# Up sums taken from tile 0's blocks, vector work moved to odd blocks, and all seven low parts of x on VectorE

## The chip, the core and the metric

One of the cores of a Trainium2 chip runs the whole program. The metric is the time of one execution on the device in microseconds, lower is better. TensorE (PE) multiplies, VectorE (DVE), ScalarE (ACT) and GpSimd (POOL) work on vectors, and SyncE (SP) issues every DMA. Each engine runs its own list of instructions in order and waits at semaphores.

## What is computed

Attention within chunks of 64 tokens, then two gated feed-forward layers, the second one behind an RMS norm (the reference, cut):

```
batch, n_heads, seq, head_dim = (8, 8, 576, 64)        # chunks of 64
scores = scale * (q_c @ k_c.T);  scores -= max(scores)
attn = exp(scores);  attn = attn / (sum(attn) + 1e-09);  out = attn @ v_c
x = out as (4608 tokens, 512)
x = (silu(x @ w_gate) * (x @ w_val)) @ w_out           # layer 0, d_ff 1536
xn = x / sqrt(mean(x * x) + 1e-06) * rms_g
x = (silu(xn @ w_gate2) * (xn @ w_val2)) @ w_out2      # layer 1
```

## The kernel before

**Split products.** Every float32 product runs on TensorE as three passes, high by high, high by low and low by high. The high part of an operand is a copy to the type fp32r, always made by ScalarE; the low part is the operand minus its high part, made by VectorE or GpSimd (`split_..._hi` and `split_..._lo` in the code). The low halves are what the engines wait for most.

**Tiles.** The 4608 tokens are nine tiles of 512. Tile 0 goes alone, straight: twelve steps f, one for each 128 columns of d_ff, in front of everything for layer 0 and at the very end for layer 1. The other eight tiles go in four pairs per layer. A pair is handled as a 2x2 block matrix by a scheme with seven products in place of eight (the names 11, S1, S2, 12, S3, S4, 22). One block n is one step of 128 columns of d_ff for a pair: seven up products (six matmuls of 512 columns each) and, 16 products later, seven down products (three matmuls each), interleaved on TensorE. With 8 pairs (q = 0 to 3 in layer 0, 4 to 7 in layer 1) of twelve blocks there are 96 blocks. Position i = 0 to 6 in a block is the index of its up product, and the lists of all engines are written as loops over (n, i). The work on h, which is shared by two blocks, falls due in even blocks only: `h_s1`, `h_s2`, `h_12` and four or five low parts.

**x.** At the end of a pair the next pair's x is prepared: four sums by GpSimd (`x_sum`), seven high parts by ScalarE (`split_x_hi`, L1111) and seven low parts (`split_x_lo`), of which VectorE makes 0, 2, 4, 5 (L868) and GpSimd 1, 3, 6 (L1380), each of 128x1024 elements. TensorE's up product j of the next pair needs low part j.

**Weights.** The scheme needs sums of the weight blocks beside the blocks. They are made on the way and written to DRAM (wu_kept, wd_kept), from where the blocks load them. A piece k of the list `PREP` is loaded from the inputs (`load_prep`), summed by GpSimd (`sum_prep`, L1340, four subtractions of 128x128), split by ScalarE (L1103) and by VectorE (even k, L866) or GpSimd (odd k, L1359), and stored (`store_prep`, two DMAs of 256 KB where it is a sum). There are four buffers in a ring. Layer 0 has 24 up pieces and 12 down pieces; 17 of these 36 pieces are made beside tile 0's steps, 19 in the first blocks, and the 72 of layer 1 in two pieces per block over the pairs 1 to 4. Tile 0 itself loads the raw blocks to ow_raw (`load_odd_up`), splits them to ow and stores these.

**Attention and norms.** Tile 0's steps and the blocks 1 to 8 of pairs 0 to 2 each take one unit of attention (128 tokens) along: `center` and `divide` on VectorE, `soft_exp`, `turn` and `keep_x` on ScalarE. Pairs 3 to 7 load x of layer 1 and norm it instead: seven operations of GpSimd (`square`), one `sq_high`, `sq_low`, two matmuls, a root, four reciprocals (`invert`) and four scalings (`normalize`) for each of two tiles, placed by `NORM_AT` = (10, 37), a position counted in products from the start of the pair.

**Order.** In a step of tile 0 the list of ScalarE is: silu, the softmax of the next unit, the high half of h, the high halves of the prep pieces, `keep_x` of the unit before, the high half of the next ow. TensorE's scores of a unit wait for `keep_x` (xraw_done) two units back.

## Time and profile before

| | us |
|---|---|
| median of 3 executions | 1758.36 |
| lowest and highest | 1755.55, 1759.67 |
| the profiled execution | 1759.37 |
| its span in the profile | 1757.6 |
| TensorE busy | 1686.9 (96%) |
| VectorE busy | 1252.5 (71%) |
| GpSimd busy | 979.0 (56%) |
| ScalarE busy | 868.1 (49%) |

TensorE is the engine to read: it is at work nearly all the time, so the profile is read for the places where it isn't, and for the engine that stands in front of it there. The matmuls overlap, and a row shows each with some 0.39 us while they start 0.227 us apart; times between starts are the ones to use. A mean share of an engine over the whole span says little, since its work comes in bursts that are tied to a position in the block.

### The profile page before, as it was taken

The numbers are of one execution on the slowest core, as the hardware profiler recorded it, in microseconds if no ns is written. First come the engines' busy times: TensorE is split into PE (matmuls) and PEld (weight loads), VectorE is DVE, ScalarE is ACT, GpSimd is POOL, SyncE is SP. The second block draws the span as 40 slices with busy tenths as digits, with TensorE's granted clock in tenths as the row PEclk, the third lists the DMA queues.
The fourth block names the chain that finished last, engine by engine and source line by source line (L and its number), as shares of the span: only waits on it lengthen the run. The fifth ranks groups of instructions, "written<-read, shape, count | busy, mean of one in ns | idle before, by whom it ended". The sixth has DMA issues, their size and how long they took to land.

```text
span 1757.6 us, 26808 instructions
## 1 busy us (share of the span) xinstructions
PE 1686.9 (96%) x9379; PEld 1359.2 (77%) x9379; DVE 1252.5 (71%) x1680; ACT 868.1 (49%) x1435; POOL 979.0 (56%) x826
## 2 busy tenths in 40 slices
PE   7897999999999999999999999999999999999999
PEld 5676777777777778777877777787878787888787
DVE  5455677777768777778887878777877787766711
ACT  5664566547555667544544544443444344434311
POOL 3547666755458355776678676655565556533200
PEclk9998999999999999999999999999999999999999
DMA  7989899689987998789878987675567556655662
GB/s 281 353 314 322 297 321 299 223 283 333 304 265 241 328 299 285 245 309 316 269 243 299 330 282 236 221 252 189 189 222 252 188 189 207 242 189 189 232 228 85
DMA packets 265189, 454.76 MB, mean 259 GB/s; under 512 B 14560, under 2 KB 125152, under 8 KB 263904
## 3 DMA queue, kind: packets, MB, share of 16 engines
q1 hardware_dynamic: 265056, 453.04, 75.6%
q8 instruction: 76, 1.25, 0.3%
q14 instruction: 57, 0.47, 0.1%
...
## 4 chain that ended last, share of the span: by engine, by line
PE 54%; DVE 15%; issue 7%; DMA 2%; POOL 1%; SPq 0%; ACT 0%; DVEq 0%
PE up_b L682 13%; PE up_e L682 9%; PE up_a L682 8%; PE dn_b L713 7%; PE dn_e L713 5%; PE dn_a L713 5%; DVE acc L930 4%; DVE h_lo L914 4%; PE up_e L723 2%; DVE h_sum L898 2%; PE up_a L723 2%; DMA prep_raw<-wu_in 1%; DVE xraw L945 1%; DVE x_lo L871 1%; DVE kp L939 1%
## 5 line engine op out<-in xcount | busy, mean ns | idle before, releaser
L682 PE MATMUL up_b<-x_hi,wu 128*128 128x512 f32 x1152 | 404.0, 391 | 2.8 <-DVE h_even L881 2.0
L682 PE MATMUL up_e<-x_hi,wu 128*128 128x512 f32 x768 | 275.4, 399 | 2.0 <-POOL x_lo L1383 2.0
L682 PE MATMUL up_a<-x_hi,wu 128*128 128x512 f32 x768 | 267.7, 389 | 0.8 <-DMA wu<-wu_kept 0.8
L682 PEld LDWEIGHTS up_b<-x_hi,wu 128*128 128x128 f32 x1152 | 216.3, 188 | 53.1 <-DVE h_even L881 5.0
L713 PE MATMUL dn_b<-h_hi,wd 128*128 128x512 f32 x576 | 226.3, 393 | 6.8 <-DVE h_lo L914 6.5
L930 DVE TENSOR_TENSOR acc<-dn_b,acc 128x512 f32<-128x512 f32 x256 | 175.1, 684 | 72.2 <-PE dn_b L713 71.5
L682 PE MATMUL up_b<-x_lo,wu 128*128 128x512 f32 x576 | 224.5, 390 | 0.0
L1407 POOL TENSOR_TENSOR h_lo<-h_even,h_hi 128x512 fp32r<-128x512 f32 x48 | 65.0, 1353 | 262.7 <-ACT h_hi L1180 262.7
L930 DVE TENSOR_TENSOR acc<-dn_e,acc 128x512 f32<-128x512 f32 x176 | 120.3, 684 | 120.5 <-PE dn_e L713 120.4
L1388 POOL TENSOR_TENSOR h_even<-gate,h_even 128x512 f32<-128x512 f32 x96 | 140.0, 1467 | 74.0 <-DVE h_even L886 59.8
L682 PEld LDWEIGHTS up_e<-x_hi,wu 128*128 128x128 f32 x768 | 144.6, 188 | 35.0 <-issue 2.4
L713 PE MATMUL dn_e<-h_hi,wd 128*128 128x512 f32 x384 | 152.2, 396 | 18.9 <-DVE h_lo L914 18.6
L682 PEld LDWEIGHTS up_a<-x_hi,wu 128*128 128x128 f32 x768 | 144.1, 188 | 31.2 <-DMA wu<-wu_kept 1.2
L914 DVE TENSOR_TENSOR h_lo<-h_sum,h_hi 128x512 fp32r<-128x512 f32 x144 | 160.2, 1139 | 1.3 <-POOL h_sum L1401 1.3
L1163 ACT ACTIVATE gate<-up_b 128x512 f32<-128x512 f32 x96 | 57.4, 597 | 196.8 <-PE up_b L682 196.1
L682 PE MATMUL up_e<-x_lo,wu 128*128 128x512 f32 x384 | 150.3, 391 | 0.0
L1180 ACT ACTIVATE h_hi<-h_sum 128x512 fp32r<-128x512 f32 x192 | 120.3, 626 | 60.8 <-DVE h_sum L898 52.2
L713 PE MATMUL dn_a<-h_hi,wd 128*128 128x512 f32 x384 | 149.4, 389 | 0.0
L682 PE MATMUL up_a<-x_lo,wu 128*128 128x512 f32 x384 | 149.4, 389 | 0.0
L713 PEld LDWEIGHTS dn_b<-h_hi,wd 128*128 128x128 f32 x576 | 108.4, 188 | 35.7 <-issue 9.7
L1109 ACT ACTIVATE prep<-prep_raw 128x512 fp32r<-128x512 f32 x108 | 66.4, 626 | 127.6 <-POOL prep_raw L1352 79.6
L682 PEld LDWEIGHTS up_b<-x_lo,wu 128*128 128x128 f32 x576 | 108.3, 188 | 22.2
...
## 6 DMA issues: line engine op xcount, KB each, us to landing
...
```

Of the source, the lines that this page charges most:

```text
L682: mm = pe.matmul(up_ps[BANK_OF[i]][:, :], wu[:, slot, c, wp, W_AT[i], :], (x_hi, x_lo)[xp][:, i, c, :], start=OPENS[i] and c == 0 and z == ...
L713: mm = pe.matmul(dn_ps[BANK_OF[j]][:, :], wd[:, slot, wp, W_AT[j], :], (h_hi, h_lo)[hp][:, j, :], start=OPENS[j] and z == 0, stop=z == 2, ...
L723: mm = pe.matmul(to[:, :], ow[:, slot, k % 2, wp, BLOCK_AT[of], :], (x_hi, x_lo)[xp][:, xi, k % 2, :], start=k == 0 and z == 0, stop=k == ...
L871: dve.tensor_tensor(x_lo[:, j, :, :], of, x_hi[:, j, :, :].bitcast(fp32), ALU.subtract).then_inc(x_lo_dve, 1)
L898: dve.tensor_tensor(h_sum[:, 1, :], h_buf(2 * g, 0), h_buf(2 * g + 1, 0), ALU.add).then_inc(h_sum_dve, 1)
L914: dve.tensor_tensor(h_lo[:, j, :], of, h_hi[:, j, :].bitcast(fp32), ALU.subtract).then_inc(h_lo_dve, 1)
L930: dve.tensor_tensor(to, dn_ps[of][:, :], to, ALU.add).then_inc(acc_done, 1)
L1109: act.activation(hi, raw, ACT.Copy).then_inc(prep_hi, 1)
L1163: act.activation(gate[:, t, :], up_ps[t][:, :], ACT.Silu).then_inc(silu_done, 1)
L1180: act.activation(h_hi[:, j, :], of, ACT.Copy).then_inc(h_hi_done, 1)
L1388: pool.tensor_tensor(h_buf(n, t), gate[:, t, :], h_buf(n, t), ALU.mult).then_inc(h_pool, 1)
L1407: pool.tensor_tensor(h_lo[:, j, :], of, h_hi[:, j, :].bitcast(fp32), ALU.subtract).then_inc(h_lo_pool, 1)
```

## The change

1. `X_LO_DVE` and `X_LO_POOL` go. All seven low parts of x are made by VectorE: 0 to 5 in the last block of the pair before, 6 in block 0. ScalarE's high parts are moved by a position to suit.
2. The low part of h named 22 goes from VectorE to GpSimd, at position 4 of an even block.
3. All 24 up pieces of layer 0 are summed beside tile 0, from ow_raw in place of an own load: `sum_odd_up(f)` makes both pieces of a step with four operations of 128x2x128, one step ahead. `split_up_lo` overwrites ow_raw and so waits for these sums. Only the 12 down pieces are left for the first blocks of pair 0.
4. Layer 1's pieces go in four per two blocks: loads in an even block, the low parts in the odd one behind it.
5. `NORM_AT` becomes `NORM_STEPS`, a table with a place for each operation: reciprocals and scalings of the two tiles fall in blocks 5 and 9.
6. In the attention blocks `divide` comes ahead of the low part of S4. SP's list takes the loads of q, k and v ahead of the stores.

```diff
-NORM_AT = (10, 37)
-X_LO_DVE = (0, 2, 4, 5)
-X_LO_POOL = (1, 3, 6)
+NORM_STEPS = {
+    "square": (((1, 3), (1, 5), (2, 3), (2, 4), (2, 5), (3, 1), (3, 1)), ((6, 2), (6, 3), (6, 4), (6, 5), (6, 5), (7, 1), (7, 1))),
+    "high": (((3, 3),), ((7, 3),)), "low": (((3, 5),), ((7, 5),)), "sum": (((4, 2),), ((8, 2),)), "root": (((4, 6),), ((8, 6),)),
+    "invert": (((5, 1), (5, 2), (5, 2), (5, 3)), ((9, 1), (9, 2), (9, 2), (9, 2))),
+    "normalize": (((5, 4), (5, 5), (5, 6), (5, 6)), ((9, 3), (9, 4), (9, 5), (9, 5))),
+}
-H_LO_DVE = {"S1": 1, "S2": 2, "12": 3, "S4": 4, "22": 5}
-H_LO_POOL = {"11": 1, "S3": 2}
+H_LO_DVE = {"S1": 1, "S2": 2, "12": 3, "S4": 4}
+H_LO_POOL = {"11": 1, "S3": 2, "22": 3}
...
-PREP_LOAD, PREP_SUM, PREP_HI, PREP_LO, PREP_STORE = (2, 2), (None, 8), (5, 10), (6, 11), (7, 12)
...
+            at = ((1, None, 6, 8, 10), (1, 5, 7, 9, 11), (2, None, 8, 9, 11), (2, 8, 9, 10, 12))[nth]
...
             def split_up_lo(f):
                 slot = f % ODD_RING
                 dve.wait_ge(wu_hi, f + 1)
+                dve.wait_ge(prep_sums, PREP_SUMS[2 * f])
...
-                    if (q, f) == (0, 0) and i in (0, 3):
-                        split_x_lo(0, 4 + i // 3)
-                    if f == FC - 1 and q < ALL_PAIRS - 1 and i in (1, 3, 5, 6):
-                        split_x_lo(q + 1, X_LO_DVE[i // 2])
+                    for j in {0: (3,), 1: (4,), 2: (5,), 3: (6,)}.get(i, ()) if n == 0 else ():
+                        split_x_lo(0, j)
+                    for j in {1: (0,), 2: (1,), 3: (2, 3), 4: (4,), 5: (5,)}.get(i, ()) if f == FC - 1 and q < ALL_PAIRS - 1 else ():
+                        split_x_lo(q + 1, j)
+                    if f == 0 and q and i == 3:
+                        split_x_lo(q, 6)
...
             def save_u2(n):
                 act.wait_ge(up_done, 7 * n + 3)
+                if n % 2 and n > 1:
+                    act.wait_ge(h_lo_pool, 3 * (n // 2))
...
+            def sum_odd_up(f):
+                slot, b = f % ODD_RING, 2 * f % PREP_RING
+                of = lambda name: ow_raw[:, slot, :, 1, BLOCK_AT[name], :]
+                to = lambda name: prep_raw[:, b:b + 2, 1, BLOCK_AT[name], :]
+                pool.wait_ge(ow_loaded[slot], 16 * (f // ODD_RING + 1))
+                for k in (2 * f, 2 * f + 1):
+                    if k >= PREP_RING:
+                        pool.wait_ge(prep_stored[k % PREP_RING], PREP_STORED[k - PREP_RING])
+                pool.tensor_tensor(to("11"), of("12"), of("11"), ALU.subtract).then_inc(prep_sums, 2)
...
-                if f:
-                    for k in ODD_PREP_AT[f - 1]:
-                        if k % 2:
-                            split_prep_lo(k)
-                for k in ODD_PREP_AT[f]:
-                    sum_prep(k)
+                if f == 0:
+                    split_prep_lo(1)
                 if f % 2 == 0 and f:
                     split_down_lo(f // 2)
-                for nth in {9: (1, 2), 10: (3, 4)}.get(f, ()):
+                if f + 1 < FC:
+                    split_prep_lo(2 * f + 3)
+                if f + 2 < FC:
+                    sum_odd_up(f + 2)
+                for nth in {10: (1, 2), 11: (3, 4)}.get(f, ()):
                     x_sum(0, nth)
-                if f == FC - 1:
-                    split_x_lo(0, 1)
```

What moves on VectorE, from the last block of pair 1 (q = 1, f = 11) into block 0 of pair 2; x_lo is a low part of x, acc the gathering of a down product, h_odd the sums val2 and val1, h_sum the first sum of h. Before:

```order
L871 TENSOR_TENSOR x_lo<-xraw,x_hi 128x1024
L930 TENSOR_TENSOR acc<-dn_e,acc 128x512
L871 TENSOR_TENSOR x_lo<-qv1,x_hi 128x1024
L881 TENSOR_TENSOR h_odd<-up_b,h_odd 128x512
L930 TENSOR_TENSOR acc<-dn_b,acc 128x512
L886 TENSOR_TENSOR h_odd<-up_e,h_odd 128x512
L930 TENSOR_TENSOR acc<-dn_a,acc 128x512
L871 TENSOR_TENSOR x_lo<-xraw,x_hi 128x1024
L930 TENSOR_TENSOR acc<-dn_b,acc 128x512
L871 TENSOR_TENSOR x_lo<-kp2,x_hi 128x1024
L898 TENSOR_TENSOR h_sum<-h_even,h_odd 128x512
```

and now, in the same place:

```order
L872 TENSOR_TENSOR x_lo<-xraw,x_hi 128x1024
L872 TENSOR_TENSOR x_lo<-qv0,x_hi 128x1024
L931 TENSOR_TENSOR acc<-dn_e,acc 128x512
L872 TENSOR_TENSOR x_lo<-qv1,x_hi 128x1024
L872 TENSOR_TENSOR x_lo<-xraw,x_hi 128x1024
L882 TENSOR_TENSOR h_odd<-up_b,h_odd 128x512
L931 TENSOR_TENSOR acc<-dn_b,acc 128x512
L872 TENSOR_TENSOR x_lo<-xraw,x_hi 128x1024
L887 TENSOR_TENSOR h_odd<-up_e,h_odd 128x512
L931 TENSOR_TENSOR acc<-dn_a,acc 128x512
L872 TENSOR_TENSOR x_lo<-kp2,x_hi 128x1024
L931 TENSOR_TENSOR acc<-dn_b,acc 128x512
```

Six low parts stand in the block in place of four, two of them ahead of val2 (h_odd from up_b), and none directly in front of h_sum.

GpSimd in tile 0's steps 1 and 2 (L1331 and L1340 are the low half of ow, L1359 and L1383 that of a piece). Before:

```order
L1331 TENSOR_TENSOR ow<-ow_raw,ow 128x512
L1359 TENSOR_TENSOR prep<-prep_raw,prep 128x512
L1346 TENSOR_TENSOR prep_raw<-prep_raw 128x128
L1348 TENSOR_TENSOR prep_raw<-prep_raw 128x128
L1350 TENSOR_TENSOR prep_raw<-prep_raw 128x128
L1352 TENSOR_TENSOR prep_raw<-prep_raw 128x128
L1337 TENSOR_TENSOR wd<-wd_raw,wd 128x512
L1331 TENSOR_TENSOR ow<-ow_raw,ow 128x512
```

and now:

```order
L1340 TENSOR_TENSOR ow<-ow_raw,ow 128x512
L1383 TENSOR_TENSOR prep<-prep_raw,prep 128x512
L1371 TENSOR_TENSOR prep_raw<-ow_raw 128x2x128
L1372 TENSOR_TENSOR prep_raw<-ow_raw 128x2x128
L1374 TENSOR_TENSOR prep_raw<-ow_raw,prep_raw 128x2x128
L1376 TENSOR_TENSOR prep_raw<-ow_raw,prep_raw 128x2x128
L1340 TENSOR_TENSOR ow<-ow_raw,ow 128x512
L1346 TENSOR_TENSOR wd<-wd_raw,wd 128x512
```

The sums of a step are four wide operations on ow_raw, and the low half of ow comes directly behind the sums that read what it overwrites.

VectorE in block 5 of pair 3 and the start of block 6 (kp1 holds the row sums). Before, the reciprocals and scalings stood in block 4, among the work on h:

```order
L939 RECIPROCAL kp1<-kp1 128x128
L914 TENSOR_TENSOR h_lo<-h_odd,h_hi 128x512
L945 SCALAR_TENSOR_TENSOR xraw<-xraw,rms_g,kp1 128x512
L930 TENSOR_TENSOR acc<-dn_e,acc 128x512
L945 SCALAR_TENSOR_TENSOR xraw<-xraw,rms_g,kp1 128x512
L881 TENSOR_TENSOR h_even<-up_b,h_even 128x512
L930 TENSOR_TENSOR acc<-dn_b,acc 128x512
L945 SCALAR_TENSOR_TENSOR xraw<-xraw,rms_g,kp1 128x512
L886 TENSOR_TENSOR h_even<-up_e,h_even 128x512
```

and now:

```order
L940 RECIPROCAL kp1<-kp1 128x128
L882 TENSOR_TENSOR h_odd<-up_b,h_odd 128x512
L931 TENSOR_TENSOR acc<-dn_b,acc 128x512
L946 SCALAR_TENSOR_TENSOR xraw<-xraw,rms_g,kp1 128x512
L887 TENSOR_TENSOR h_odd<-up_e,h_odd 128x512
L931 TENSOR_TENSOR acc<-dn_a,acc 128x512
L946 SCALAR_TENSOR_TENSOR xraw<-xraw,rms_g,kp1 128x512
L931 TENSOR_TENSOR acc<-dn_b,acc 128x512
L946 SCALAR_TENSOR_TENSOR xraw<-xraw,rms_g,kp1 128x512 x2
L899 TENSOR_TENSOR h_sum<-h_even,h_odd 128x512
```

The last two scalings stand in front of the next even block's first sum of h.

## Rows read from the trace of the kernel before

**Rows 1.** Windows by stage: us; busy PE, PEld, DVE, ACT, POOL; clock, DMA share, GB/s.
```profile
33.50:132.20 98.70, 87.00 (x801) 67.75 (x799) 53.52 (x96) 61.15 (x93) 46.24 (x62) 0.95 0.94 331
132.20:166.30 34.10, 27.24 (x117) 22.00 (x111) 15.22 (x15) 14.03 (x21) 27.20 (x26) 0.90 0.91 324
166.30:356.40 190.10, 184.20 (x1266) 147.02 (x1265) 142.19 (x201) 115.69 (x195) 132.04 (x134) 0.99 0.86 289
356.40:554.40 198.00, 192.60 (x1302) 153.79 (x1301) 148.98 (x222) 115.89 (x197) 111.57 (x95) 0.99 0.84 283
554.40:748.60 194.20, 190.89 (x1301) 152.62 (x1300) 148.20 (x222) 115.88 (x196) 110.79 (x95) 1.00 0.85 287
748.60:934.20 185.60, 176.68 (x761) 141.32 (x761) 150.36 (x177) 89.30 (x150) 136.65 (x114) 1.00 0.85 286
934.20:1117.30 183.10, 175.52 (x761) 141.54 (x760) 148.27 (x175) 87.71 (x146) 131.85 (x105) 1.00 0.81 273
1117.30:1641.90 524.60, 520.11 (x2277) 425.81 (x2277) 395.75 (x489) 230.56 (x379) 266.93 (x177) 1.00 0.62 212
```

**Rows 2.** Timeline of PE, starts of blocks: start, us, engine, line, operation.
```profile
424.01 0.39 PE L682 MATMUL up_a<-x_hi,wu 128*128 128x512 f32 x1
...
440.46 0.39 PE L682 MATMUL up_a<-x_hi,wu 128*128 128x512 f32 x1
...
1146.49 0.39 PE L682 MATMUL up_a<-x_hi,wu 128*128 128x512 f32 x1
...
1160.77 0.39 PE L682 MATMUL up_a<-x_hi,wu 128*128 128x512 f32 x1
```

**Rows 3.** Timeline of PE, tile 0 and a transpose: in brackets the wait.
```profile
33.51 0.39 PE L723 MATMUL up_a<-x_hi,ow 128*128 128x512 f32 x1
...
43.73 0.50 PE L723 MATMUL up_a<-x_hi,ow 128*128 128x512 f32 x1
...
76.83 0.24 PE L608 MATMUL att<-early_sets 64*64 64x64 f32 x1 [3.88 <-ACT xraw L1089]
...
155.69 0.76 PE L723 MATMUL up_a<-x_hi,ow 128*128 128x512 f32 x1 [6.86 <-POOL ow L1331]
...
476.41 0.66 PE L624 MATMUL att<-ident,q 128*128 128x128 f32 x4 [0.33 <-DVE q L839]
```

**Rows 4.** Timeline of POOL, tile 0's step 3.
```profile
71.41 0.46 POOL L1346 TENSOR_TENSOR prep_raw<-prep_raw 128x128 f32<-128x128 f32 x1 [8.73 <-DMA prep_raw<-wu_in]
```

**Rows 5.** Timeline of ACT, the same step.
```profile
76.05 0.36 ACT L1089 ACTIVATE xraw<-att 128x256 f32<-128x256 f32 x1
```

**Rows 6.** DMA from 33.5 to 132.2 us: in 40 slices, and in all.
```profile
GB/s 286 281 400 320 334 376 397 407 391 357 354 271 370 391 257 393 400 407 392 206 355 295 335 404 354 333 398 402 399 218 352 315 282 401 393 398 396 201 13 0
DMA packets 20187, 32.66 MB, mean 331 GB/s; under 512 B 1488, under 2 KB 7120, under 8 KB 20176
```

**Rows 7.** Timeline of DVE, an odd block and an even one.
```profile
1140.57 0.69 DVE L930 TENSOR_TENSOR acc<-dn_e,acc 128x512 f32<-128x512 f32 x1 [3.39 <-PE dn_e L713]
...
1211.49 2.57 DVE L914 TENSOR_TENSOR h_lo<-h_sum,h_hi 128x512 fp32r<-128x512 f32 x2
```

**Rows 8.** Groups by line and form: count | busy us, mean ns | idle before.
```profile
L875 DVE TENSOR_TENSOR x_lo<-xraw,x_hi 128x1024 fp32r<-128x1024 f32 x2 | 2.4, 1218 | 0.0
...
L871 DVE TENSOR_TENSOR x_lo<-qv,x_hi 128x1024 fp32r<-128x1024 f32 x8 | 21.1, 2638 | 0.0
...
L945 DVE SCALAR_TENSOR_TENSOR xraw<-xraw,rms_g,kp 128x512 f32<-128x512 f32 x36 | 42.5, 1181 | 0.0
...
L1383 POOL TENSOR_TENSOR x_lo<-xraw,x_hi 128x1024 fp32r<-128x1024 f32 x16 | 44.3, 2768 | 4.4 <-ACT x_hi L1125 4.4
```

**Rows 9.** Timeline of DVE, into pair 2.
```profile
551.46 0.68 DVE L881 TENSOR_TENSOR h_odd<-up_b,h_odd 128x512 f32<-128x512 f32 x1
552.06 0.68 DVE L930 TENSOR_TENSOR acc<-dn_b,acc 128x512 f32<-128x512 f32 x1
...
558.30 1.78 DVE L898 TENSOR_TENSOR h_sum<-h_even,h_odd 128x512 f32<-128x512 f32 x1
```

189 lines of the change are left out of this document (93 added, 96 removed).

## The prediction

> **What bounds the kernel now.** I read the windows by stage first, then the starts of blocks on TensorE, then the rows in front of each late start. TensorE is busy for 96% of its span of 1757.6 us, so what can be won is the time in which it has nothing to run. An undisturbed block without attention takes 1160.77 - 1146.49 = 14.28 us; one with a unit of attention takes 440.46 - 424.01 = 16.45, so a unit costs 2.17 [rows 2]. A tile pair is twelve blocks: 12 x 14.28 = 171.4 us bare, and 188.7 with its eight units. Against that stand the windows [rows 1]. Tile pair 0 took 190.1, and its own floor is 180.5, as its first 16 down steps of 0.68 (10.9) are missing and tile 0's last down step (2.7) is added: 9.6 us lost. Pairs 1 and 2 took 198.0 and 194.2: 9.3 and 5.5 lost. Pairs 3 and 4 took 185.6 and 183.1; with about 1 us for two row sums each they lost 13.2 and 10.7. The 36 blocks of pairs 5 to 7 took 524.6 against 514.1 and 2.5 of row sums: 8.0. Together 56 us in the 96 blocks.
>
> Tile 0 ahead of them loses more in less time. One of its steps with a unit takes 43.73 - 33.51 = 10.2 us when nothing is late [rows 3], and one without takes 8.2 (36 matmuls at 0.227). Eight of 10.3 and three of 8.2 make 107, and the windows from 33.5 to 166.3 hold 98.7 + 34.1 = 132.8 us [rows 1]: 26 lost. Tile 0 of layer 1 behind the pairs has no late work that the edit touches.
>
> **Why tile 0 waits.** The chain can be read off four engines in order of time. GpSimd waited 8.73 us for the load of prep_raw and began its sums at 71.41 [rows 4]. ScalarE stood all that time in front of the split of these pieces, and behind it in its queue was the copy of xraw, which began at 76.05 [rows 5]. TensorE could start the next scores at 76.83 only, 3.88 us late, and the same happens at every second step; the largest hole is 6.86 us at 155.69, on the low half of ow from GpSimd [rows 3]. The edit takes this chain apart: the up sums are made from ow_raw, which is in SBUF for tile 0 anyway, a whole step ahead of ScalarE's split, and in the GpSimd queue split_up_lo stands ahead of x_sum. Waits of that kind should go whole.
>
> **What tile 0 pays instead.** The DMA traffic. From 33.5 to 132.2 it moved 32.66 MB, 4.08 MB for each of eight steps [rows 6]. Per step the new kernel moves half a MB of ow in, 1 MB of ow out, 0.75 MB of q, k and v, 0.25 in and 0.5 out of wd, and two pieces of two stores of 256 KB, 4 MB or 4.19 million bytes in all: seventeen prep loads of 256 KB go, and seven more pieces of 512 KB are stored (24 for 17). So the traffic doesn't shrink. At 357 GB/s, the 32.66 MB over the 91.5 us to 125, where it ran without a pause, a step takes 11.7 us; at the 400 of its best slices it takes 10.5. A store that is late reaches TensorE by the ring only: sum_odd_up(f+2) needs the stores of pieces 2f and 2f+1, which are issued about a step earlier, and its result is wanted some 6 us after it is due, so part of the lag is absorbed. I take 11.2 us a step, 89.6 for eight instead of 98.7 (ends 84 and 94), a saving of 9. The last three steps and the start of block 0 took 34.1; with the hole of 6.86 gone and traffic that is lighter by q, k and v I take 28 (ends 26 and 33), a saving of 6. The sums themselves: a 128x128 sum takes 0.46 us [rows 4], four wide ones of 128x2x128 perhaps 0.75 each, between that and a 128x512 one, so 3 us per step of GpSimd, which had long idle gaps here. They come once before step 0, ahead of the low half of ow that TensorE needs at 24.3: 1 us lost (0 to 3). Tile 0: 9 + 6 - 1 = 14 us saved, bounds 3 and 24.
>
> By the Trainium skill (HBM Reference, Specifications) the share of one core of HBM is about 358 GB/s, and a core that streams alone measures well above it, about 425. The trace holds both: 357 on average here and single slices near 400. By the first figure a step would take 11.7 us and tile 0 would save some 10.
>
> **Where the blocks wait, and what is moved there.** VectorE is the engine that is late, and only in even blocks: there the sums of h and their low parts are due, while in an odd block it idles, 3.39 us before one gather [rows 7]. Its work and GpSimd's slow each other: an x_lo of 128x1024 takes 1.22 us when GpSimd is silent, and 2.64 on average where the two meet most; GpSimd needs 2.77 [rows 8].
>
> The start of a pair. At pair 2, GpSimd was still at x_lo when the block began, its product for h_odd came behind it, and VectorE, with an x_lo of its own, began h_sum at 558.30 [rows 9], 3.9 us into the block of 554.4 [rows 1]. TensorE lost 1.8 us to it at pairs 2, 3 and 4, 4.8 at pair 1 and 0.6 at pairs 5 to 7. With x_lo off GpSimd the product is free at about 14 us of the block before. VectorE has eight PSUM operations, 0.6 from start to start [rows 9] (4.8), and six x_lo of 1.22 (7.3) in that block, 12.1 of its 14.3 us; the seventh comes later. It should reach h_sum 2.4 us into the block, 1.5 earlier than now. Saving 7, bounds 2 and 10. The place to watch is the block before: two x_lo now stand ahead of val2. The second can't start before TensorE's fourth product and its split (about 8.7 us in), and val2 is due at 12.2: it comes at 11.9 if the x_lo takes 1.22, and 1 us late per pair if it takes 2.6.
>
> The transposes of attention waited 0.33 us for VectorE's divide [rows 3], and the block ran 0.5 longer, in about ten blocks; the divide now comes before the low part of S4, and that of 22 has left the engine. Saving 4, bounds 2 and 5.
>
> Preparation and norms. Now two pieces are split per block at its end and in even blocks too; afterwards four per two blocks, all vector work on them in the odd one. The reciprocals (0.94) and the scalings (1.18 on average [rows 8]) of one half stood in blocks 4 and 8 of the pair, among the h work; they are now in blocks 5 and 9. Read block by block as in rows 2, the stretches from block 2 to block 9 lose 9.4 us in pair 3, 7.9 in pair 4 and 3 in pairs 5 to 7. The new place isn't free: in block 5 VectorE has 4.8 us of PSUM work, 3.6 of reciprocals and 4.2 of scalings, two scalings behind the last gather, so it enters block 6 about 1.3 us late, where the margin before TensorE waits is 0.5 to 1.9 (in the block that begins at 1205.74 the first low part ends at 1212.8 [rows 7], and TensorE takes it at 1213.2). I leave 0.5 us for each of five pairs, and 5 us for GpSimd's squares, which now stand in block 2 and 6. Of 20 us, 13 come back; bounds 5 and 18.
>
> The low part of 22 goes to GpSimd: 48 of 1.4 to 1.7 us, in place of 24 x_lo of 2.8, so that engine's total is as before; its result is wanted 4 steps later, and save_u2's new wait is on a finished thing. Nothing. The x sums stay in blocks 9 to 11 and slow VectorE there; only the preparation that ran beside them is gone: 3 (0 to 5). Pair 0 has twelve pieces left instead of nineteen and its x_lo from one engine: 2 (-1 to 4).
>
> Blocks: 7 + 4 + 13 + 3 + 2 = 29 us saved, bounds 8 and 42. All: 29 + 14 = 43. The profiled execution took 1759.37 us, 1 above the median of 1758.4 and 1.8 above its own span; 1759.4 - 43 = 1716.4, and 1716 stands for the median.
>
> **The rivals.** (1) Traffic holds tile 0: the ring passes a late store on, steps stay at 12 us and the end at 33. Tile 0 saves 4 and the time is 1759.4 - 29 - 4 = 1726. For it: the queues are already full for 94% of that stretch [rows 1]. Against: the holes of TensorE follow ScalarE's order, not the landings. (2) The blocks give back half: contention stays, because the same operations meet elsewhere, for instance squares and x sums of 1.2 to 2.8 us beside x_lo. Blocks save 14, tile 0 14: 1731. With (1) it makes 1741. (3) Slower: the wait moves into block 11. If GpSimd still works through it, each x_lo takes 2.64 us; six are 15.8 and with 4.8 of PSUM work 20.6 us in a block of 14.3, so val2, val1 and then h_sum come 6 us late, and eight pairs lose up to 48 us. It decides from an x_lo of about 1.6 us on, where the block is full; to cancel 43 us it must be near 2.6 in every pair. What GpSimd has there (a low part of h, two products, the end of an x sum) is some 5 us of 14, so I expect 1.5. (4) The edit doesn't do what it says, because the waits were for something else: within 0.2% of now, 1755 to 1762. The rows name GpSimd and VectorE in front of each hole, so it gets little.
>
> **How the numbers follow.** The forecast, 1702 to 1724, gets 0.57; rival 1 0.13; rival 2 with or without 1 0.19; rival 3 0.05; nothing to see 0.02; faster than 1702 (the whole of both upper bounds would give 1693) 0.04. The range of 1702 to 1738 leaves out the last three and the slow end of rival 2 and holds a little over 8 in 10. A measurement of this kernel tells 0.2%, 3.5 us, from no change; faster by more than that gets 0.93, within it 0.03, slower 0.04.
>
> **What would show it.** In the profile afterwards: the starts of tile 0's steps 10.2 to 11.5 us apart with no wait for xraw, and block 0 at 150 to 153 us (rival 1: above 160); 128x1024 x_lo on VectorE near 1.5 us (rival 3: above 2.2, with waits of up_b for h_odd in block 11); pairs 1 to 4 at 192, 191, 177 and 176 us; a start of a pair with at most 1 us of wait on dn_e. If block 6 of pairs 3 to 7 loses more than 1 us, the norms were put too late. The prediction is wrong if tile 0 is no shorter, or if the pairs together lose more than 40 us against their floors.

## The result and the profile after

| | before | after |
|---|---|---|
| median, us | 1757.9 (1755.6 to 1759.7) | 1739.9 (1737.5 to 1742.9) |
| span of the profiled execution | 1757.6 | 1735.7 |
| VectorE, GpSimd busy | 1252.5, 979.0 | 1193.2, 945.4 |

The ratio is 0.990, 95% interval 0.988 to 0.992: faster by 18 us, where 43 were forecast. The profiled execution is one of the quicker ones; its span is 21.9 us shorter than that of before, and the accounts below are made on these two spans.

The windows by stage of the changed kernel, cut where its own stages begin (columns as in [rows 1]):

```profile
28.50:120.70 92.20, 84.01 (x801) 65.48 (x800) 60.66 (x99) 62.09 (x96) 59.10 (x53) 0.98 1.01 359
120.70:146.30 25.60, 25.32 (x116) 20.41 (x110) 11.68 (x14) 11.97 (x19) 20.45 (x17) 1.00 1.02 357
146.30:350.30 204.00, 186.97 (x1265) 149.19 (x1264) 139.96 (x197) 115.31 (x191) 114.58 (x104) 0.97 0.73 249
350.30:545.60 195.30, 190.71 (x1302) 152.80 (x1301) 142.79 (x221) 116.83 (x199) 113.07 (x102) 1.00 0.84 294
545.60:740.30 194.70, 190.59 (x1302) 152.70 (x1300) 142.57 (x220) 116.73 (x199) 112.98 (x102) 1.00 0.85 295
740.30:920.70 180.40, 175.72 (x761) 143.06 (x760) 139.67 (x174) 88.69 (x150) 129.35 (x116) 0.99 0.85 294
920.70:1096.90 176.20, 173.87 (x761) 142.13 (x760) 133.89 (x170) 84.57 (x142) 114.86 (x96) 1.00 0.78 266
1096.90:1619.90 523.00, 518.72 (x2277) 426.11 (x2276) 372.15 (x479) 228.23 (x379) 259.82 (x188) 1.00 0.63 213
```

Against [rows 1], block 0 begins at 146.3 in place of 166.3: tile 0 gave 20 us, of which some 2 are chance (below). The 96 blocks together took 1473.6 us in place of 1475.6: they gave 2, where 29 were forecast. The rows show where: pair 0 grew from 190.1 to 204.0 us, pair 1 shrank by 2.8, pair 2 stayed (194.2 to 194.7), pairs 3 and 4 shrank by 5.2 and 6.9, the last three by 1.6. The waits of TensorE from block 0 to the end of the blocks (us in total, times, longest):

```profile
PE dn_e L712 <- DVE h_lo L915: 19.5, 20, 2.5
PE up_e L681 <- DVE x_lo L872: 6.3, 1, 6.3
PE up_b L681 <- DVE h_odd L882: 4.8, 7, 0.7
PE att L626 <- DVE qv L838: 3.8, 1, 3.8
PE dn_b L712 <- DVE h_lo L915: 1.9, 4, 0.5
```

Every one names VectorE. In tile 0 the waits for xraw, of which the kernel before had these,

```profile
PE att L608 <- ACT xraw L1089: 9.7, 3, 3.9
PE att L624 <- ACT xraw L1089: 1.1, 1, 1.1
```

shrank to the first row here. And the one wait for the low half of ow, 6.86 us [rows 3], became four with together 5.8 (second row), each at the first product of a step, which needs the halves that GpSimd makes:

```profile
PE att L610 <- ACT xraw L1089: 0.9, 2, 0.5
PE up_a L722 <- issue: 5.8, 4, 3.3
```

**The start of pair 0**: the second up product waits 6.3 us for low part 1 of x. Timelines of ScalarE, GpSimd and VectorE there:

```profile
145.37 1.06 ACT L1125 ACTIVATE x_hi<-qv 128x1024 fp32r<-128x1024 f32 x1 [3.93 <-POOL qv L1393]
147.85 1.06 ACT L1125 ACTIVATE x_hi<-qv 128x1024 fp32r<-128x1024 f32 x1 [1.41 <-POOL qv L1396]
148.81 0.61 ACT L1216 ACTIVATE first_h<-gate 128x512 fp32r<-128x512 f32 x1
```

```profile
141.96 3.38 POOL L1393 TENSOR_TENSOR qv<-xraw 128x1024 f32<-128x1024 f32 x1
145.42 2.40 POOL L1396 TENSOR_TENSOR qv<-qv,xraw 128x1024 f32<-128x1024 f32 x1
```

```profile
149.46 1.21 DVE L958 TENSOR_TENSOR first_h<-gate,first_h 128x512 fp32r<-128x512 f32 x1 [5.20 <-ACT first_h L1216]
150.59 4.75 DVE L872 TENSOR_TENSOR x_lo<-qv,x_hi 128x1024 fp32r<-128x1024 f32 x2
```

The x sums (qv) start one step of tile 0 later than before; ScalarE's high half of h stands behind both high parts, and VectorE's low part 1 behind that half. **Block 2 of pair 0**: a piece's low part stands ahead of val1 and divide on VectorE and waits for ScalarE, so the transposes wait 3.8 us. VectorE's piece, val1 and divide, and then TensorE:

```profile
176.84 1.37 DVE L866 TENSOR_TENSOR prep<-prep_raw,prep 128x512 fp32r<-128x512 f32 x1 [1.56 <-ACT prep L1109]
178.13 0.68 DVE L887 TENSOR_TENSOR h_odd<-up_e,h_odd 128x512 f32<-128x512 f32 x1
...
180.87 1.47 DVE L838 TENSOR_TENSOR qv<-qv,row_scale 128x512 f32<-128x512 f32 x1
```

```profile
182.39 1.12 PE L626 MATMUL att<-ident,qv 128*128 128x128 f32 x4 [3.77 <-DVE qv L838]
```

**Odd attention blocks and block 11**: S4's low part now ends behind divide (0.93 us late, block 17.62 in place of 16.97), and block 11 takes 15.26 us, 0.98 above the floor, behind h_odd.

### The profile page after: what moved, and what is told of

The parts are those of the page before. It is cut to its first block, busy times and chain, and to the rows that moved or that the text cites. A ratio compares the mean times of both kernels' runs of the same rounds, so it can differ in the third digit from the quotient of the medians.

```text
span 1735.7 us, 26850 instructions
## 1 busy us (share of the span) xinstructions
PE 1674.5 (96%) x9379; PEld 1355.9 (78%) x9379; DVE 1193.2 (69%) x1656; ACT 863.0 (50%) x1435; POOL 945.4 (54%) x802
## 4 chain that ended last, share of the span: by engine, by line
PE 45%; DVE 4%; issue 2%; ACT 0%; DVEq 0%
PE up_b L681 11%; PE up_e L681 7%; PE up_a L681 7%; PE dn_b L712 6%; PE dn_e L712 4%; PE dn_a L712 4%; PE up_e L722 2%; PE up_a L722 2%; DVE acc L931 1%; DVE h_sum L899 1%; DVE h_lo L915 1%; PE att L742 0%; PE dn_b L742 0%; PE dn_e L742 0%; PE dn_a L742 0%
## 5 line engine op out<-in xcount | busy, mean ns | idle before, releaser
L712 PE MATMUL dn_e<-h_hi,wd 128*128 128x512 f32 x384 | 151.8, 395 | 20.9 <-DVE h_lo L915 20.2
L1407 POOL TENSOR_TENSOR h_even<-gate,h_even 128x512 f32<-128x512 f32 x96 | 133.3, 1402 | 34.6 <-DVE h_even L887 25.8
L712 PE MATMUL dn_a<-h_hi,wd 128*128 128x512 f32 x384 | 149.5, 389 | 0.1
L681 PE MATMUL up_a<-x_lo,wu 128*128 128x512 f32 x384 | 149.5, 389 | 0.0
L915 DVE TENSOR_TENSOR h_lo<-h_sum,h_hi 128x512 fp32r<-128x512 f32 x144 | 143.6, 1023 | 3.7 <-ACT h_hi L1182 3.7
L1426 POOL TENSOR_TENSOR h_lo<-h_sum,h_hi 128x512 fp32r<-128x512 f32 x48 | 77.9, 1623 | 90.3 <-ACT h_hi L1182 90.3
```

The source lines that it names most:

```text
L681: mm = pe.matmul(up_ps[BANK_OF[i]][:, :], wu[:, slot, c, wp, W_AT[i], :], (x_hi, x_lo)[xp][:, i, c, :], start=OPENS[i] and c == 0 and z == ...
L712: mm = pe.matmul(dn_ps[BANK_OF[j]][:, :], wd[:, slot, wp, W_AT[j], :], (h_hi, h_lo)[hp][:, j, :], start=OPENS[j] and z == 0, stop=z == 2, ...
L915: dve.tensor_tensor(h_lo[:, j, :], of, h_hi[:, j, :].bitcast(fp32), ALU.subtract).then_inc(h_lo_dve, 1)
L1407: pool.tensor_tensor(h_buf(n, t), gate[:, t, :], h_buf(n, t), ALU.mult).then_inc(h_pool, 1)
L1426: pool.tensor_tensor(h_lo[:, j, :], of, h_hi[:, j, :].bitcast(fp32), ALU.subtract).then_inc(h_lo_pool, 1)
```

## The experiments

Seventeen kernels, each timed beside the kernel before on the same chip. "Start" is where block 0 begins in the profiled execution.

| run | median us | ratio to before (95%) | start |
|---|---|---|---|
| after | 1739.9 | 0.990 (0.988 to 0.992) | 146.3 |
| b_s4first | 1728.2 | 0.984 (0.982 to 0.985) | 145.7 |
| c_x3late | 1733.3 | 0.987 (0.985 to 0.988) | 149.5 |
| a_xsum9 | 1739.3 | 0.990 (0.989 to 0.992) | 154.9 |
| e_stores | 1744.9 | 0.993 (0.992 to 0.995) | 154.3 |
| h_handover | 1739.3 | 0.991 (0.989 to 0.992) | 149.3 |
| h2_handover | 1739.1 | 0.990 (0.988 to 0.991) | 151.6 |
| p_prep | 1738.2 | 0.990 (0.988 to 0.991) | 147.9 |
| f_xsum10 | 1742.4 | 0.992 (0.991 to 0.993) | 147.6 |
| d_xsplit | 1736.1 | 0.990 (0.988 to 0.991) | 145.3 |
| u_prep | 1760.4 | 1.002 (1.001 to 1.003) | 146.5 |
| du_both | 1761.8 | 1.002 (1.001 to 1.004) | 148.0 |
| n_norms | 1741.8 | 0.991 (0.990 to 0.993) | 150.5 |
| y_22 | 1746.0 | 0.994 (0.993 to 0.996) | 147.9 |
| v_best | 1718.1 | 0.978 (0.976 to 0.980) | 150.5 |
| w2, w2b | 1721.1, 1717.9 | 0.980, 0.979 (0.977 to 0.981) | 150.3, 147.2 |
| w3 | 1715.9 | 0.977 (0.976 to 0.978) | 149.8 |

The start moves by chance: ten profiles in which nothing ahead of it differs (after, b_s4first, c_x3late, p_prep, f_xsum10, u_prep, n_norms, y_22, w2, w2b) have it between 145.7 and 150.5, with a mean of 147.9. So a median within 3 us of another is read from the blocks, not from the total.

### The order of S4's low part

```diff
+                    if h_now and i == 5:
+                        split_h_lo(g, "S4")
                     for u in unit_steps(n, i, 1):
                         center(u)
                     for u in unit_steps(n, i, 5):
                         divide(u)
-                    if h_now and i == 5:
-                        split_h_lo(g, "S4")
```

> Only the low part of S4 goes back ahead of center and divide. Theory: the 0.93 us waits for it at the start of the odd blocks with attention go, these take 16.97 (as before) or less instead of 17.62, and with some 12 such blocks the time is 7 to 10 us lower, some 1732; the low part of 22, which has left the engine, stood behind divide and so gives the transposes nothing. Rival: the engine is late by one operation whatever the order, the transposes wait for divide as long as S4 did, the odd blocks stay at 17.5 or more and the time at 1740.

The largest single gain, 11.7 us. The same table of waits, of this run:

```profile
PE att L626 <- DVE qv L838: 6.6, 4, 3.8
PE up_e L681 <- DVE x_lo L872: 6.3, 1, 6.3
PE dn_e L712 <- DVE h_lo L915: 5.7, 7, 1.8
```

The wait on dn_e went from 19.5 us in 20 places to 5.7 in 7, while the one on the transposes grew by 2.8 only. The odd blocks 3, 5 and 7 of pair 1 took 16.62 to 16.67 us (17.61 and more as changed, 16.97 before): S4's product stands directly ahead of the transposes in TensorE's list, so S4 first is the order by due time. The odd blocks with attention of pairs 0 to 2 make 10.3 of the 12.8 us by which the blocks became shorter; 2.0 are of pair 3, where the edit moves nothing, and so are chance. The kernel before had that order too. Why its 16.97 became 16.65 is open: S4's low part took 1.50 us there (at 405.81, beside a product of GpSimd) and 0.70 here (at 391.10). The low part of 22 stood behind divide before, so that its leaving doesn't explain it.

### Low part 3 of x behind val2

```diff
-                    for j in {1: (0,), 2: (1,), 3: (2, 3), 4: (4,), 5: (5,)}.get(i, ()) if f == FC - 1 and q < ALL_PAIRS - 1 else ():
+                    for j in {1: (0,), 2: (1,), 3: (2,), 4: (3, 4), 5: (5,)}.get(i, ()) if f == FC - 1 and q < ALL_PAIRS - 1 else ():
```

> Only the low part 3 of x goes behind val2 in block 11 of each pair. Theory: the wait of 0.68 us for h_odd in block 11 goes or shrinks to that of the one low part left ahead, block 11 takes 14.3 to 14.6 us instead of 15.26, and the time is 5 to 7 us lower, some 1734. Rival: VectorE is full over the whole block, so that the same 0.7 to 1 us comes back at the start of the next pair, as a wait for h_sum or for low part 5: same time.

As expected: block 11 took 14.29 us in all seven pairs, block 0 behind it 14.56 instead of 14.68, and the median fell by 6.6 us (7 x 0.98 = 6.9). Nothing came back.

### The start of pair 0, three times

```diff
-                for nth in {10: (1, 2), 11: (3, 4)}.get(f, ()):
+                for nth in {9: (1, 2), 10: (3, 4)}.get(f, ()):
                     x_sum(0, nth)
```

> Only the four x sums of pair 0 go back to tile 0's steps 9 and 10 (the change had moved them to 10 and 11), with ScalarE's high parts 1 and 2 in step 10. My theory now: they are the cause of the late start of pair 0 (ScalarE's last high half of h waited behind the high parts 1 and 2, these for GpSimd's sums, and TensorE's second product of block 0 for low part 1, 6.26 us, with about 3 us of a lower clock behind it). Then block 0 takes 14 to 16 us in place of 20.4 and the whole 6 to 9 us less than the changed kernel, some 1732. Rival, the one engine that makes all seven low parts is the cause: then block 0 still takes 19 us or more, and the time stays at 1738 to 1740.

Half right. Block 0 took 12.24 us in place of 20.41, so the late x sums are the cause of its wait. But the time stayed: the start came at 154.9. GpSimd's rows at the end of tile 0 in this run:

```profile
136.97 2.39 POOL L1390 TENSOR_TENSOR qv<-xraw 128x1024 f32<-128x1024 f32 x1
139.43 2.67 POOL L1393 TENSOR_TENSOR qv<-qv,xraw 128x1024 f32<-128x1024 f32 x1
142.06 1.71 POOL L1337 TENSOR_TENSOR ow<-ow_raw,ow 128x512 fp32r<-128x512 f32 x1
```

The sums now stood ahead of the last low half of ow, for which TensorE waited 4.19 us. The end of block 0, which counts both, was 166.7 as changed and 167.1 here. Two other orders (code cut):

```diff
+                if f == 10:
+                    x_sum(0, 1)
                 if f + 1 < FC:
                     split_prep_lo(2 * f + 3)
```

(and ScalarE's `odd_high` of step 11 ahead of the high parts 1 and 2)

> The changed kernel with two moves at the end of tile 0: GpSimd makes the first x sum ahead of the low part of the last up piece, and ScalarE the high half of h of step 11 ahead of the high parts 1 and 2 of x. The sums stay behind the low halves of ow, which the run with sums in step 9 delayed. Theory: the late start of pair 0 is a chain of order (sum, high part, high half of h, low half, low part 1) and falls apart: low part 1 ends near 149 us in place of 154, TensorE waits 1 to 2 us in place of 6.26, block 0 takes 14 to 16 us in place of 20.4, with the start at 146 to 147, and the time is 4 to 6 us lower, some 1735. Rival: GpSimd's work there is full (sums of 2.4 to 3.4 us each, all needed in the next 10 us), so that the wait moves to the next product: block 0 still 18.5 or more and the time 1738 to 1740.

```diff
+                if f in (9, 10):
+                    x_sum(0, f - 8)
                 if f + 1 < FC:
                     split_prep_lo(2 * f + 3)
...
-                for nth in {10: (1, 2), 11: (3, 4)}.get(f, ()):
+                for nth in {11: (3, 4)}.get(f, ()):
```

> The changed kernel with the first two x sums of pair 0 in GpSimd's gaps of tile 0's steps 9 and 10, where it waits 1.2 us for ScalarE and 0.8 for a store, each ahead of the low part of a piece, and behind the low half of ow; ScalarE's high part 1 in step 10, 2 in step 11. Theory: the handover is bound by how much of GpSimd's work lies behind its last low half of ow; with 4.8 us of sums in gaps of 3, step 11 starts at most 2 us late, and low part 1 is ready when block 0 starts: start plus length of block 0, now 166.7 (170.6 and 167.5 in two trials), becomes 160 to 163, the time 1734 to 1736. Rival: any sum beside tile 0 delays it by its own length: 165 or more.

The end of block 0 was 167.5 and 167.8. The wait of TensorE there fell from 6.3 to 4.3 and to 2.1 us, but the start came later, at 149.3 and 151.6. Both theories fell (the second had expected 160 to 163), and the three medians are within 1 us of the changed kernel's. The ten profiles above, all with the changed order, end block 0 between 165.9 and 171.8, with a mean of 168.6, so a gain of 1 to 2 us by order isn't excluded. That the amount of GpSimd's work between its last up sums and pair 0 sets the end is what is left; it is argued, as no run took work away there.

### Pair 0's down pieces

```diff
-            at = (2, 8, 10, 11, 12)
+            at = (2, 8, 10, 12, 13)
```

> Only the low parts of the ten down pieces in pair 0's first blocks come one position later, so that VectorE's share stands behind val1 and divide and not ahead of them. Theory: this is what delays the transposes at block 2 (3.77 us, with a lower clock behind it) and S4's low part at blocks 3 and 5 (1.93 and 2.46): block 2 takes 17 us or less in place of 21.7, blocks 3 and 5 17.7 in place of 18.6 and 19.1, and the time is 6 to 8 us lower, some 1733. Rival: VectorE is behind there because block 0 ended late and everything was pushed together, so block 2 still waits 3 us or more and the time stays within 2 us of 1740.

Block 2 took 17.85 us in place of 21.73, near the expectation, and the wait of the transposes fell from 3.77 to 0.89. The time stayed, 1738.2 where 1733 was expected: a new wait of 1.4 us for a weight block stored late appeared, S4's low part, still last, was 2.18 us late at block 3 instead of 1.93, and blocks 3 and 5 took 20.34 and 20.46 us in place of 18.60 and 19.13. The last is partly chance, since both blocks have a quick and a slow value in kernels with unchanged pieces too (block 3 took 20.4 us in e_stores, block 5 20.7 in c_x3late; last section). With S4 first (w2, below) they took 17.3 and 17.0.

### What gave the starts of pairs 1 to 7

The start of a pair lost its wait as forecast, block 0 of pairs 1 to 4 going from 16.1 to 19.1 us down to 14.7. The forecast put this down to the low parts of x. The two candidates were undone singly and together; in u_prep the pieces of layer 1 return to their old positions.

```diff
-            (m, nth), e = divmod(k - 36, 4), 0
-            n = PREP_PERIODS[m]
-            at = ((1, None, 6, 8, 10), (1, 5, 7, 9, 11), (2, None, 8, 9, 11), (2, 8, 9, 10, 12))[nth]
+            m, e = divmod(k - 36, 2)
+            n = PREP_BLOCKS[m]
+            at = ((2, None, 5, 6, 7), (2, 8, 10, 11, 12))[e]
```

> The changed kernel with the low parts 1, 3 and 6 of x back on GpSimd, at the places of before in the blocks; the rest stays as changed. Theory: this part of the change is what removed the waits at the start of a pair, so these come back (block 0 of pair 1 from 14.7 to about 19, of pairs 2 to 4 to about 16, 5 to 7 to 14.9) while block 11 gets back some 0.5 us each; pair 0 starts no earlier, since its low part 1 hangs on the x sums either way. Sum about 8 us slower than the changed kernel, 1748. Rival: the seven low parts on one engine cost what they bring (the late start of pair 0 and block 11 are theirs): block 0 of pair 0 is 4 us or more shorter and the time is 1738 to 1741.

> The changed kernel with the 72 pieces of layer 1 back at the places of before (two per block, blocks 1 to 9 of pairs 1 and 2, 0 to 9 of pair 3, 0 to 7 of pair 4); all seven low parts of x stay on VectorE. Theory: the wait at the start of a pair came from the pieces in blocks 9 and 10 and the low parts on GpSimd together, so with GpSimd free of low parts the starts of pairs 2 to 4 stay at 14.7 to 15.2 us, while the blocks inside pairs 3 and 4 lose 3 to 6 us each again: time 1746 to 1750. Rival: the pieces alone decide the start: block 0 of pairs 2, 3 and 4 takes 16 us again.

> Both undone: low parts 1, 3 and 6 of x on GpSimd and the pieces of layer 1 at the places of before. Theory: now GpSimd ends its low part late, and block 0 of pairs 2, 3 and 4 takes 15.8 to 16.2 us as before, that of pairs 1, 5, 6 and 7, which have no pieces ahead of them, 14.9. Rival (neither is the cause, but the low part of 22 that left VectorE): 14.9 in all pairs.

| median us; block 0 of pairs 2, 3, 4; block 11 of pairs 1, 2 | pieces as changed | pieces as before |
|---|---|---|
| low parts all on VectorE | 1739.9; 14.7, 14.7, 14.7; 15.3, 15.3 | 1760.4; 15.1, 15.0, 14.7; 17.7, 16.8 |
| 1, 3 and 6 on GpSimd | 1736.1; 14.9, 14.9, 14.9; 14.3, 14.3 | 1761.8; 17.4, 17.4, 19.0; 14.6, 14.6 |

So the theory for d_xsplit fell: with the pieces out of blocks 9 and 10 GpSimd reaches the product for h_odd early enough even with its low parts. Its rows at the start of pair 3 in d_xsplit (block 0 begins at 740.11), against [rows 9] where VectorE got it after 3.9 us:

```profile
736.02 3.40 POOL L1425 TENSOR_TENSOR x_lo<-xraw,x_hi 128x1024 fp32r<-128x1024 f32 x1
739.38 1.30 POOL L1430 TENSOR_TENSOR h_odd<-gate,h_odd 128x512 f32<-128x512 f32 x1
```

The wait at the start appears only with both undone and only in the pairs behind pieces, as the theory for du_both said (pairs 1, 5, 6 and 7 began with 14.9), though block 0 was longer than the 16 us expected and the 16.1 of before. So either move alone takes the wait out of block 0. With the pieces back and the low parts on VectorE it shows up in block 11 instead, and the two blocks together take 32.7, 31.8 and 31.5 us at pairs 2, 3 and 4, against 32.0, 32.0 and 33.6 in du_both. TensorE's waits in u_prep from 500 to 1100 us, that is from the last blocks of pair 1 into pair 4:

```profile
PE dn_e L712 <- DVE h_lo L915: 12.0, 9, 2.2
PE up_b L681 <- DVE h_odd L882: 5.8, 3, 1.9
PE up_b L681 <- ACT up_b L1136: 5.4, 2, 2.8
```

Pair 1 is a case of its own. Its block 0 fell from 19.09 to 14.68 us, half of what the starts gained, and took 14.86 in du_both too, so neither move is the cause. In the kernel before, GpSimd still summed pieces of layer 0 up to block 10 of pair 0 (the last at 334.34), and its low part 3 of x ended at 359.47, 3.1 us into the block; in du_both, without pieces there, it ended 0.7 us ahead of block 0. That points to item 3 of the change, which no run undid.

The pieces' new places are worth 20 us, more than the whole change brought, and more than the 6 to 10 us that were expected of them. This holds for the changed kernel: 8.8 us of the loss stand in the odd attention blocks of pairs 1 and 2, where S4's low part, behind divide, comes 1.74 us late in u_prep and 0.93 as changed; the kernel before had the old places and S4 first, and took 16.97 there. The low parts of x on VectorE alone are worth nothing beside them, and cost 1 us per pair in block 11 that c_x3late takes back. Block 0 of pair 0 alone gains by it: 23.3 us in d_xsplit against 20.4.

### The x sums of the later pairs

```diff
-                    if q < ALL_PAIRS - 1 and (f, i) in ((9, 6), (10, 1), (10, 3), (10, 5)):
-                        x_sum(q + 1, {6: 1, 1: 2, 3: 3, 5: 4}[i])
+                    if q < ALL_PAIRS - 1 and (f, i) in ((10, 3), (10, 4), (10, 5), (11, 0)):
+                        x_sum(q + 1, {3: 1, 4: 2, 5: 3, 0: 4}[i])
```

> Only the four x sums of pairs 1 to 7 move from the end of block 9 and the odd positions of block 10 to positions 3, 4 and 5 of block 10 and 0 of block 11. Theory: in block 10 of pairs 3 to 6 the first sum, which now waits for the last scaling, stands ahead of h_s3 on GpSimd and beside h_s1 and h_s2 on VectorE (2.50 and 1.67 us in place of 0.68); with it gone block 10 of pair 3 takes 15 to 15.5 us in place of 18.2 and that of pairs 4 to 6 14.3 to 14.8 in place of 16.1, in all 6 us: some 1734. Rival: the sums are only met elsewhere, by the low parts in block 11, which takes 16.5 us or more: 1738 or above.

The rival holds. Block 10 of pairs 4 to 6 fell to the floor, 14.28, and block 11 rose from 15.3 to 17.3, 16.7 and 17.1. The two blocks of pair 4 took 31.3 us before the edit and 31.6 after it, and the median stayed (1742.4): what the sums cost beside VectorE's two-input operations was paid at the other place. Rows of the changed kernel in block 10 of pair 3 show the price, GpSimd first:

```profile
889.47 2.39 POOL L1393 TENSOR_TENSOR qv<-xraw 128x1024 f32<-128x1024 f32 x1 [1.29 <-DVE xraw L946]
891.83 1.74 POOL L1413 TENSOR_TENSOR h_sum<-h_even 128x512 f32<-128x512 f32 x1
```

```profile
889.31 0.68 DVE L931 TENSOR_TENSOR acc<-dn_b,acc 128x512 f32<-128x512 f32 x1
889.91 2.50 DVE L899 TENSOR_TENSOR h_sum<-h_even,h_odd 128x512 f32<-128x512 f32 x1
892.45 1.67 DVE L905 TENSOR_TENSOR h_sum<-h_sum,h_even 128x512 f32<-128x512 f32 x1
894.04 0.68 DVE L893 TENSOR_TENSOR h_odd<-gate,h_odd 128x512 f32<-128x512 f32 x1
```

VectorE's sum ended at 892.41, 0.55 after GpSimd's end at 891.86; the next one at 894.12, 0.55 after GpSimd's 893.57. Each lost the whole of the rest of GpSimd's operation. The Trainium skill (SBUF — State Buffer, SBUF: two separate sides) describes this as an exclusive lock on the port pair that the two engines share, where whichever starts first has it for its whole instruction and the other blocks. The two rows agree: both times VectorE's operation started later and ended 0.55 us behind GpSimd's, less than the 0.68 that it takes alone.

### The norms, the low part of 22, and tile 0's stores

n_norms writes the table as the two old places again:

```diff
+NORM_AT_ = (10, 37)
+NORM_STEPS = {name: tuple(tuple(divmod(at + p, 7) for p in ps) for at in NORM_AT_) for name, ps in {
+    "square": range(7), "high": (8,), "low": (9,), "sum": (12,), "root": (14,), "invert": range(16, 20), "normalize": range(20, 24)}.items()}
```

> The changed kernel with the norms back at the two places of before (positions 10 and 37). Open: how much of what pairs 3 to 7 won is the norms'. Theory from the two traces: block 5 of pairs 5 to 7 goes back from 14.3 to 15.9 us and block 10 from 16.1 to 14.7, so that the move is worth little (within 2 us, 1738 to 1743), and the gain of pairs 3 and 4 was the pieces'. Rival (the prediction's): the norms' move is worth 5 us or more, 1745 or above.

The theory holds for the total: 1741.8, 1.9 us above the changed kernel and inside what the start moves by chance. Inside, block 10 of pair 3 fell from 18.19 to 14.76, and its blocks 6 and 7 rose by 1.3 and 1.0. Pairs 3 and 4 are 2.5 us shorter with the old places, pairs 5 to 7 1.1 longer (pair 3 takes 178.4 to 182.2 us in the kernels above that don't change its work, so the 2.5 is near chance). The new places mostly moved the loss from blocks 3 to 9 into block 10.

```diff
-H_LO_DVE = {"S1": 1, "S2": 2, "12": 3, "S4": 4}
-H_LO_POOL = {"11": 1, "S3": 2, "22": 3}
+H_LO_DVE = {"S1": 1, "S2": 2, "12": 3, "S4": 4, "22": 5}
+H_LO_POOL = {"11": 1, "S3": 2}
```

> The changed kernel with the low part of 22 back on VectorE, behind divide. Prediction's step: worth nothing, 1738 to 1742. Rival: GpSimd's 48 extra operations or VectorE's fewer ones matter; on VectorE it comes 0.7 to 1 us after S4's, already late at the odd blocks, so the down product of 22 waits as well and the odd blocks with attention take 18 us in place of 17.6, time 1744 or above.

The rival holds in size, 6.1 us slower, though hardly in place: blocks 3 and 5 of pairs 1 and 2 grew by 0 to 0.6 us, but block 9 of pairs 1 and 2 took 17.7 in place of 16.8, block 11 of every pair 15.9 in place of 15.3, and block 7 of pair 2 20.2. So the move of 22 gave some 6 us, with S4's low part behind divide; beside S4 first it wasn't tried.

```diff
             for f in range(FC):
+                for k in (2 * f, 2 * f + 1):
+                    store_prep(k)
                 if f + 1 < 2 * UNITS:
                     load_qk(UNITS + f + 1)
                     load_v(UNITS + f + 1)
...
-                for k in (2 * f, 2 * f + 1):
-                    store_prep(k)
```

> Only SyncE's order in tile 0: the stores of the two up pieces come first in a step, ahead of q, k and v and of ow. Theory: the waits of GpSimd's sums for a store (6.3 us ahead of step 3, 5.3 ahead of step 7) set these two steps 3.3 and 2 us late, with a lower clock behind them, by the place of the stores in the queue; they shrink by the 3 us that the loads of q, k and v took to issue, and block 0 starts 3 to 6 us earlier (140 to 143). Rival: the traffic decides (94% of that stretch), the stores land when they can, and what comes later instead is ow or q: block 0 at 145 to 148, the same time.

Wrong way: 5 us slower, with the start at 154.3. In the changed kernel GpSimd waits for a store:

```profile
49.56 0.74 POOL L1371 TENSOR_TENSOR prep_raw<-ow_raw 128x256 f32<-128x256 f32 x1 [6.26 <-DMA wu_kept<-prep]
```

With the stores first TensorE waits for a load instead (waits from 22 to 60 us in e_stores):

```profile
PE att L610 <- DMA kp<-k_in: 5.5, 1, 5.5
```

The order chose which transfer came late. That one must come late is argued from the full queues (359 GB/s at a share of 1.01); cutting the bytes themselves was not tried.

### All of it together

v_best joins b_s4first, c_x3late, p_prep and h2_handover, with the second tile's reciprocals and scalings one position earlier; w2 has the first three alone, with pair 0's stores where they were (`at = (2, 8, 10, 12, 12)`); w3 is w2 with h2_handover; w2b is w2 again beside w3.

> What helped, together: S4's low part ahead of center and divide, low part 3 of x behind val2, pair 0's pieces one position later, the x sums in GpSimd's gaps as in the run before, and the reciprocals and scalings of the second tile one position earlier. If the effects add: -11 -6.5 -2 -4 -3, some 1714 (1710 to 1720). If they share a cause: 1722 or more.

> The three edits that won by themselves, without the x sums' move and the norms' move: S4's low part ahead of center and divide, low part 3 of x behind val2, pair 0's pieces on VectorE one position later with their stores where they were (in the run with everything, TensorE waited 3.1 us for a weight block stored late, and blocks 9 and 10 of pairs 3 to 6 lost 0.7 to 2 us to the earlier scalings). Theory: the losses of that run go, 1711 to 1716. Rival: the wait for the weight block comes from the traffic and stays: 1717 to 1720.

> The run w2 (S4's low part first, low part 3 of x behind val2, pair 0's pieces one position later) with the first two x sums of pair 0 in GpSimd's gaps. Open: whether the handover gives anything when pair 0 behind it is mended. If the waits are of one piece of GpSimd's work, start plus length of block 0 stays at 167 to 170 and the time within 2 us of w2's on the same chip. If the shorter stall counts (2.1 us in place of 6.3, and less of a low clock behind it), it is 2 to 4 us below.

> The run w2 once more, on the chip of w3, for the comparison: 1718 to 1722.

The gains add up: 11.7 + 6.6 + 1.7 would make 1719.9, and w2 gave 1721.1 and 1717.9. The 1711 to 1716 expected of w2 was too low. Its wait for the weight block fell to 0.9 us, from 3.1 in v_best, but with it the start of pair 0 had its long wait again (block 0 20.9 and 20.4 us, 16.3 in v_best). v_best's earlier scalings cost 0.7 us in each block 10 of pairs 4 to 6 and 1.3 in block 9 of pair 3. w3 is the quickest kernel found, 1715.9, 2.3% below the kernel before and 24 us below the changed one; its lead of 2 us over w2b lies inside both intervals, so whether the handover gives anything stays open. The window of its pair 0, 14 us shorter than as changed:

```profile
149.80:339.80 190.00, 184.24 (x1266) 147.14 (x1266) 139.01 (x199) 114.91 (x190) 108.51 (x102) 0.99 0.77 262
```

## Why the prediction was wrong

The direction was right and the amount was not: 1716 forecast, 1739.9 measured, above the range's end of 1738. The terms that failed are pair 0 (2 us saved forecast, 13.9 lost) and the transposes (4 saved forecast, 4.4 lost). Its own sign of being wrong came true too: the pairs lose 54 us against their floors, where more than 40 was to mean wrong. Step by step, in block times of the two profiles:

- **Tile 0** (14 saved forecast, 20 measured, 18 by the mean start of the ten profiles). The waits for xraw went, from 10.8 us in four places to 0.9 in two, so the chain was read rightly. The eight steps took 92.2 us, not 89.6: the mean was 359 GB/s at a DMA share of 1.01, and the 400 of the best slices, which half of my 11.2 us per step rested on, never became the mean. The figure of the Trainium skill (HBM Reference, Specifications), 358 GB/s, gave an estimate of 11.7 us a step; 11.5 were measured, nearer to it than to my 11.2. The last three steps took 25.6 us (28 forecast). The stretch before step 1 gave 5 where 1 was charged. Half of that is step 0 itself (the windows' busy PE below, of before and then of after: as many matmuls in 9.2 and 6.5 us); the slow pace, 0.79 us for its first matmul, was met in e_stores and v_best again, so it is no gift of the edit.:

```profile
24.30:33.50 9.20, 9.16 (x56) 6.98 (x57) 2.62 (x6) 3.94 (x5) 6.07 (x10) 1.00 0.31 118
```

```profile
22.00:28.50 6.50, 6.50 (x57) 4.92 (x57) 2.79 (x6) 4.93 (x7) 6.04 (x7) 1.00 0.46 174
```

- **The start of a pair** (7): blocks 11 and 0 together gave 6.9 (9.2 won in block 0, 2.3 lost in block 11). Right in size by luck, as the cause was another: the four kernels above show that, with block 11 counted, the low parts' move cost 2.4 us at pairs 2 to 4 (1.6 gained where the pieces stand as before), and 4.4 of the 9.2 are pair 1's, which neither move explains. The place to watch, val2 in block 11, lost 0.98 us, as the sentence on it said for the slower x_lo: the mean was 1.63 us against the 1.5 expected, but the one directly ahead of val2 takes longer (pair 1, beside a low part of GpSimd):

```profile
540.41 2.32 DVE L872 TENSOR_TENSOR x_lo<-xraw,x_hi 128x1024 fp32r<-128x1024 f32 x1
```

- **Transposes and divide** (4): the step that failed by its reasoning. It saw that the transposes waited 0.33 us for divide and took the swap as a gain, without asking what S4's low part, now behind it, is due for. TensorE takes S4 before the transposes. Blocks 3 to 9 of pairs 1 and 2 lost 4.4 us instead.
- **Preparation and norms** (13 of 20): 18.4 us came back in blocks 2 to 9 of pairs 3 to 7, and 7.0 were lost in block 10 of pairs 3 to 6, so 11.4. The size is near. Of the 12.1 us that pairs 3 and 4 won in all, u_prep gives 8.1 back, so that much is the pieces'; n_norms gives the norms' new places -2.5 there and 1.1 in pairs 5 to 7. The rest is assigned to nothing. "0.5 us per pair left at block 6" looked at the first tile; the second tile's scalings end at block 10, where they hold the first x sum against h_s1.
- **22's low part** ("Nothing"): 6 us gained, by y_22. The step that had GpSimd's total unchanged looked at the wrong engine; what counted was that VectorE is late there.
- **The x sums** (3): 1.1 in block 10 of pairs 1 and 2.
- **Pair 0** (2): 13.9 lost, the largest miss. The diff shows the x sums going from steps 9 and 10 to 10 and 11, and the sum never priced it; nor did it see that an even piece, now first of its block's two, falls on VectorE ahead of val1. Of the 13.9, blocks 0 and 1 are 3.3, block 2 6.0 and blocks 3 and 5 3.1. Neither a_xsum9 nor p_prep alone shortened the time; with both mended and S4 first, in w3, pair 0 takes 190.0 us again.

Of the blocks' miss of 27 us pair 0 makes 16, the attention order 8 and block 10 with the x sums 3 or 4; tile 0 gave 6 of it back. Rival 2, the blocks give back half, had the shape but not the amount (1731). With rival 1 it made 1741, next to the 1739.9 measured, but by chance: that sum has tile 0 saving 4 and the blocks 14, and they gave 20 and 2. Rival 3 was seen, small, in block 11. No run undid tile 0's own part, the sums from ow_raw, so its 18 to 20 us rest on traces alone.

Three numbers of the prediction are off, with little weight. Tile 0's upper bound adds up to 23 (98.7 - 84 and 34.1 - 26), not 24. Four reciprocals of 0.94 and four scalings of 1.18 are 3.8 and 4.7 us, not 3.6 and 4.2. And pairs 5 to 7 lost 4.6 us in blocks 2 to 9, not 3.
